# Second MLP: the up products of two weight tiles by one step of Strassen's method over chunks of 768 tokens

**Profile.** One profiled execution on the slowest core, in us unless ns is written; L12 is line 12 of the kernel. 1 busy time (PEld: TensorE's weight loads), 2 busy tenths in 40 slices (PEclk: granted clock), 3 DMA queues, 4 the chain that ended last, 5 costly groups with the idle time before them and its releaser, 6 DMA issues.

```text
span 1019.3 us, 17661 instructions
## 1 busy us (share of the span) xinstructions
PE 994.1 (98%) x7112; PEld 938.9 (92%) x7112; DVE 447.0 (44%) x874; ACT 388.2 (38%) x983; POOL 58.0 (6%) x72
## 2 busy tenths in 40 slices
PE   6699999999999999999999999999999999999998
PEld 5599999999999999999999999999999999999997
DVE  5688665656566565665455432112112112112111
ACT  4567454545545454545445422212212212212211
POOL 2100210002110011100000000000000000000000
PEclk9999999999999999999999999999999999999999
DMA  8355310112201113010154500100100100100000
GB/s 196 89 154 132 84 42 19 43 42 65 65 20 43 48 42 89 19 43 13 38 152 125 170 4 1 62 1 1 62 1 1 62 2 1 62 1 1 32 1 32
DMA packets 99394, 52.48 MB, mean 51 GB/s; under 512 B 60944, under 2 KB 93424, under 8 KB 99312
## 3 DMA queue, kind: packets, MB, share of 16 engines
q1 hardware_dynamic: 98272, 51.06, 17.8%
q10 hardware_dynamic: 1040, 0.29, 0.1%
HBM read 41.89 MB, written 9.44 MB: 50 GB/s over the span
## 4 chain that ended last, share of the span: by engine, by line
PE 87%; ACT 5%; DVE 4%; issue 2%; DMA 1%; SPq 1%; POOL 0%; DVEq 0%; ACTq 0%
PE bank L634 30%; PE bank L604 17%; PE bank L590 17%; PE bank L645 14%; ACT sml L692 2%; PE bank L503 1%; PE bank L509 1%; PE bank L558 1%; PE bank L541 1%; PE bank L551 1%; DMA natk<-in_k 1%; ACT smp L683 1%; PE bank L483 1%; PE bank L527 1%; DVE wx L914 1%
## 5 line engine op out<-in xcount | busy, mean ns | idle before, releaser
L634 PE MATMUL bank<-x_hi,wx 128*128 128x384 f32 x1152 | 305.5, 336 | 1.7 <-DVE x_lo L924 1.7
L604 PE MATMUL bank<-g_hi,wx 128*128 128x288 f32 x1024 | 232.3, 302 | 0.3 <-DVE o_sb L942 0.3
L590 PE MATMUL bank<-wx 128*128 128x288 f32 x1536 | 230.3, 299 | 1.7 <-ACT relu L757 1.7
L590 PEld LDWEIGHTS bank<-wx 128*128 128x128 f32 x1536 | 211.4, 189 | 5.5 <-ACT relu L757 1.9
L634 PEld LDWEIGHTS bank<-x_hi,wx 128*128 128x128 f32 x1152 | 209.4, 188 | 6.6 <-issue 3.7
L634 PE MATMUL bank<-x_lo,wx 128*128 128x384 f32 x576 | 193.0, 335 | 0.0
L604 PEld LDWEIGHTS bank<-g_hi,wx 128*128 128x128 f32 x1024 | 171.5, 188 | 4.1 <-issue 0.5
L983 DVE TENSOR_TENSOR prod<-bank,a_sb 128x384 f32<-128x384 f32 x72 | 40.1, 557 | 301.1 <-PE bank L634 284.8
L604 PE MATMUL bank<-g_lo,wx 128*128 128x288 f32 x512 | 151.6, 296 | 0.0
L645 PE MATMUL bank<-wx,p_hi 128*128 128x512 f32 x432 | 134.4, 392 | 0.0
L757 ACT ACTIVATE relu<-bank 128x288 f32<-128x288 f32 x128 | 52.4, 409 | 154.1 <-PE bank L590 153.9
(11 more groups left out here) (61 smaller groups left out, 826.3 us busy)
## 6 DMA issues: line engine op xcount, KB each, us to landing
vnat<-in_v SPq DMA_DIRECT2D x32, 144.0 KB
o_transposed<-o_sb SPq DMA_DIRECT2D x8, 576.0 KB, 3.2
o_raw<-o_transposed SPq DMA_DIRECT2D x6, 768.0 KB, 4.6
out<-y SPq DMA_DIRECT2D x18, 256.0 KB, 2.3
natq<-in_q SPq DMA_DIRECT2D x63, 72.0 KB, 2.1
natk<-in_k SPq DMA_DIRECT2D x31, 144.0 KB, 2.8
vwin<-in_v SPq DMA_DIRECT2D x64, 51.0 KB
raw<-in_moe_w_a SPq DMA_DIRECT2D x12, 256.0 KB, 3.0
```

Of the source, the lines that this page charges most:

```text
L590: mm = nc.tensor.matmul(HB[:, 0:HALF], wi(w, kd, f), xs(x, c % 2)[:, kd], start=(kd == 0 and j == 0), stop=(kd == KD - 1 and j == 2))
L604: mm = nc.tensor.matmul(ACC[o][:, 0:HALF], wo(w, f, o), g[:, slot % GB, :], start=(f == 0 and j == 0), stop=(f == F1 - 1 and j == 2))
L634: mm = nc.tensor.matmul(dst[:, 0:CH2], wab(w, f, j * KD + kd), x[:, kd, :], start=(kd == 0 and m == 0), stop=(kd == KD - 1 and m == 2))
```

**Timings so far.**

- median of 3 runs: 1023.5 us (1020.17 to 1023.71)
- profiled execution, its own time: 1021.06 us
- span of its trace: 1019.3 us
- TensorE busy, matmuls: 994.1 us, 98% of the span
- VectorE busy: 447.0 us, 44%
- ScalarE busy: 388.2 us, 38%
- GpSimd busy: 58.0 us, 6%
- up matmuls of the second MLP (L634): 1152 + 576
- down matmuls of the second MLP (L645): 432 + 216
- granted TensorE clock, mean: 0.998
- HBM read, written: 41.89 MB, 9.44 MB

**Reference program.**

```python
def reference(q, k, v, ...):
    attn_out = _attn_ref(q, k, v)                 # 4 batches, 8 heads, 576 tokens, 64 per head
    x = attn_out.transpose(0, 2, 1, 3).reshape(2304, 512)
    h = np.maximum(x @ w_in, 0.0)                 # 512 x 2048
    x = (s * (h * h) + b) @ w_out                 # 2048 x 512
    a = x @ w_a                                   # 512 x 1536
    b = x @ w_b                                   # 512 x 1536
    return (a * b) @ w2                           # 1536 x 512
```

**Modification.** The chunk becomes 768 tokens (3 chunks, 36 steps). A step takes the two weight tiles (512 inputs by 128 units each) as a 2 by 2 matrix of blocks and the 768 tokens as another (two halves of the inputs, two halves of 384 tokens), and forms the four result blocks from seven block products in place of eight. A block product is six matmuls of 384 columns, so a step has 42 up matmuls and 18 down matmuls of 512 columns.

- Sums and differences of weight blocks (s1 to s4) and of token blocks (t1 to t4) are made by GpSimd; each operand is then split into high and low parts by ScalarE and VectorE. A prepared weight block is 4608 columns in place of 1536, for each of the two parts, so it no longer stays in SBUF: three are held (WB), and every chunk loads and prepares all 12 again.
- The products go to two banks, X (products 0, 2, 4, 5) and Y (1, 3, 6). Between them the partial sums are read: ScalarE copies X after products 0, 2 and 4, VectorE adds a copy to Y after products 1, 3 and 6, and multiplies the result blocks.
- Six of the eight banks hold the output tiles. The down matmuls of one step are woven between the products of the next, so they lag one step.
- The output copies, three at a time through the same three buffers, and the splits of the next chunk's token blocks are woven into the last and the first step of a chunk.

The diff, cut to its core:

```diff
 GB = 3
-CH2 = 384
+
+
+
+CH2 = 768
+HC = CH2 // 2
+KH = KD // 2
 NC2 = T // CH2
 TT = CH2 // P
+LEFT = KH * P
+PRODUCTS = ("a11", "b11"), ("a12", "b21"), ("s2", "t2"), ("s1", "t1"), ("s3", "t3"), ("a22", "t4"), ("s4", "b22")
+N7 = len(PRODUCTS)
+LEFT_AT = {"a11": 0, "a12": 1, "a22": 2, "s1": 3, "s2": 4, "s3": 5, "s4": 6}
+PIECES = 3
 BLK1 = KD * P + DM
-BLK2 = 2 * KD * P + DM
+BLK2 = N7 * LEFT + DM
+PIECE = BLK2 // PIECES
+RIGHT = KH * HC
 W1 = 2 * BLK1 * F1
 XS = 2 * KD * HALF
-RB = 3
+RB = 2
+WB = 3
 STAGES = 3
-EARLY2 = 6
+STEPS = NC2 * F2
...
+            def load_block2(n):
+                f = n % F2
+                past(sp, w2_lo, PIECES * (n - RB + 1))
+                for w, at, kd in ((w_b, 0, 0), (w_a, LEFT, 0), (w_a, 2 * LEFT, KH), (w_b, 3 * LEFT, KH)):
+                    src = w.rearrange("(k p) f -> p k f", p=P)[:, kd:kd + KH, f * P:(f + 1) * P]
+                    sp.dma_start(raw[:, n % RB, at:at + LEFT].rearrange("p (k c) -> p k c", k=KH), src)\
+                      .then_inc(raw_in[n % RB], 16)
+                sp.dma_start(raw[:, n % RB, LEFT + N7 * LEFT:], w2[f * P:(f + 1) * P, :]).then_inc(raw_in[n % RB], 16)
+
+            def load_o(c):
+                past(sp, x2l, N7 * c)
+                if c > 0:
+                    sp.wait_ge(o_stored, 16 * NCH)
+                for h in range(2):
+                    at = c * CH2 + h * HC
+                    src = o_dram.rearrange("(k p) t -> p k t", p=P)[:, :, at:at + HC]
+                    sp.dma_start(o_raw[:, h], src).then_inc(oraw_in, 16)
...
-            A_BANK, B_BANK = bank[:, 0], bank[:, 1]
-
-            def up_2(c, f):
-                if c == 0:
-                    pe.wait_ge(w2_hi, f + 1)
-                    pe.wait_ge(w2_lo, f + 1)
-                for j, dst in enumerate((A_BANK, B_BANK)):
-                    past(pe, (a_ready, pr_ready)[j], F2 * c + f)
-                    for kd in range(KD):
-                        if f == 0 and j == 0:
-                            pe.wait_ge(x2h, KD * c + kd + 1)
-                            pe.wait_ge(x2l, KD * c + kd + 1)
-                        for m, (w, x) in enumerate(((HI, x2_hi), (HI, x2_lo), (LO, x2_hi))):
-                            mm = nc.tensor.matmul(dst[:, 0:CH2], wab(w, f, j * KD + kd), x[:, kd, :],
-                                                  start=(kd == 0 and m == 0), stop=(kd == KD - 1 and m == 2))
-                    mm.then_inc((a_done, b_done)[j], 1)
-
-            def down_2_tile(c, f, tt):
+            def product(n, i):
+                c, f = divmod(n, F2)
+                a, b_ = PRODUCTS[i]
+                if i == 0:
+                    past(pe, pr1_ready, n)
+                elif i == 1:
+                    past(pe, c12_ready, n)
+                elif i == 2:
+                    pe.wait_ge(p1_taken, n + 1)
+                elif i == 3:
+                    pe.wait_ge(c11_ready, n + 1)
+                elif i == 4:
+                    pe.wait_ge(u2_taken, n + 1)
+                elif i == 5:
+                    pe.wait_ge(u3_taken, n + 1)
+                else:
+                    pe.wait_ge(c22_ready, n + 1)
+                pe.wait_ge(w2_lo, PIECES * n + LEFT_AT[a] * LEFT // PIECE + 1)
+                if f == 0:
+                    pe.wait_ge(x2l, N7 * c + i + 1)
+
+                dst = X_BANK if i in (0, 2, 4, 5) else Y_BANK
+                opens = i in (0, 1, 3)
+                for kd in range(KH):
+                    for m, (w, x) in enumerate(((HI, HI), (HI, LO), (LO, HI))):
+                        mm = nc.tensor.matmul(dst, left(w, n, a, kd), right(x, i)[:, kd * HC:(kd + 1) * HC],
+                                              start=(opens and kd == 0 and m == 0),
+                                              stop=(kd == KH - 1 and m == 2), skip_group_check=not opens)
+                mm.then_inc(up_done, 1)
+
+            def down_2(n, tt):
+                c, f = divmod(n, F2)
+                if tt % 3 == 0:
+                    pe.wait_ge(pl_ready, 2 * n + tt // 3 + 1)
                 if f == 0 and c == 0:
                     pe.wait_ge(acc_taken, KD // 2 * NCH)
                     pe.wait_ge(acc_taken_v, KD // 2 * NCH)
                 elif f == 0:
                     pe.wait_ge(y_ready, TT * (c - 1) + tt + 1)
+                at = tt % 3 * P
                 for m, (w, x) in enumerate(((HI, p_hi), (LO, p_hi), (HI, p_lo))):
-                    mm = nc.tensor.matmul(ACC[tt], x[:, f % GB, tt * P:(tt + 1) * P], rows2(w, f),
+                    mm = nc.tensor.matmul(ACC2[tt], x[:, n % 2, tt // 3, at:at + P], rows2(w, n),
                                           start=(f == 0 and m == 0), stop=(f == F2 - 1 and m == 2))
-                return mm
-
-            def down_2(c, f):
-                pe.wait_ge(pl_ready, F2 * c + f + 1)
-                for tt in range(TT):
-                    mm = down_2_tile(c, f, tt)
-                    if f == F2 - 1:
-                        mm.then_inc(y_done, 1)
-                    elif tt == TT - 1:
-                        mm.then_inc(p_used, 1)
-
-            for step in range(NC2 * F2):
-                up_2(*divmod(step, F2))
-                if step >= 2:
-                    down_2(*divmod(step - 2, F2))
-            down_2(NC2 - 1, F2 - 2)
-            down_2(NC2 - 1, F2 - 1)
+                if f == F2 - 1:
+                    mm.then_inc(y_done, 1)
+                elif tt == TT - 1:
+                    mm.then_inc(p_used, 1)
+
+            for n in range(STEPS):
+                for i in range(N7):
+                    product(n, i)
+                    if n > 0:
+                        for tt in ((0,), (1,), (2,), (3,), (4, 5), (), ())[i]:
+                            down_2(n - 1, tt)
+            for tt in range(TT):
+                down_2(STEPS - 1, tt)
...
-            def split_w2_hi(f):
-                act.wait_ge(g_used, F1 * (NCH - 1) + last_under(f) + 1)
-                act.wait_ge(raw_in[f % RB], 48 * (f // RB + 1))
-                nc.scalar.activation(block2(HI, f), raw[:, f % RB], ACT.Copy).then_inc(w2_hi, 1)
-
-            def split_o_hi(c, kd):
-                act.wait_ge(oraw_in, 16 * c + 16)
-                past(act, b_done, F2 * c)
-                nc.scalar.activation(x2_hi[:, kd], o_raw[:, kd], ACT.Copy).then_inc(x2h, 1)
+            def p_free(n):
+
+                c, f = divmod(n, F2)
+                if f == F2 - 1:
+                    act.wait_ge(y_done, TT * (c + 1))
+                else:
+                    act.wait_ge(p_used, (F2 - 1) * c + f + 1)
+
+            def split_w2_hi(n, i):
+                act.wait_ge(raw_in[n % RB], 80 * (n // RB + 1))
+                if i > 0:
+                    act.wait_ge(s_ready, 4 * n + 2 + i)
+                if n < WB:
+                    act.wait_ge(g_used, F1 * (NCH - 1) + blocks_above(W1 - (n + 1) * 2 * BLK2))
+                elif i == PIECES - 1:
+                    p_free(n - WB)
+                else:
+                    act.wait_ge(up_done, N7 * (n - WB + 1))
+                nc.scalar.activation(piece2(HI, n, i), raw[:, n % RB, LEFT + i * PIECE:LEFT + (i + 1) * PIECE], ACT.Copy)\
+                  .then_inc(w2_hi, 1)
+
+            def split_right_hi(c, j):
+                name = PRODUCTS[j][1]
+                if name[0] == "b":
+                    act.wait_ge(oraw_in, 32 * (c + 1))
+                else:
+                    act.wait_ge(t_ready, 4 * c + {"t1": 1, "t3": 2, "t2": 3, "t4": 4}[name])
+                if c == 0:
+                    act.wait_ge(g_used, F1 * (NCH - 1) + blocks_above(RIGHT0 - (j + 1) * 2 * RIGHT))
+                else:
+                    act.wait_ge(up_done, N7 * (F2 * c - 1) + j + 1)
+                nc.scalar.activation(right(HI, j), right_raw(name), ACT.Copy).then_inc(x2h, 1)
...
+            def take_y(c, tt):
+                act.wait_ge(y_done, TT * c + tt + 1)
+                past(act, y_stored[tt % 3], 16 * (2 * c + tt // 3))
+                nc.scalar.activation(y[:, tt % 3, :], ACC2[tt], ACT.Copy).then_inc(y_ready, 1)
+
+            for n in range(STEPS):
+                c, f = divmod(n, F2)
+                renew = f == F2 - 1 and c + 1 < NC2
+                over = f == 0 and c > 0
+                act.wait_ge(up_done, N7 * n + 1)
+                past(act, c11_ready, n)
+                nc.scalar.activation(p1_sb, X_BANK, ACT.Copy).then_inc(p1_taken, 1)
+                if renew:
+                    split_right_hi(c + 1, 0)
+                if over:
+                    split_right_hi(c, 4)
+                if n + 1 < STEPS:
+                    split_w2_hi(n + 1, 2)
+                if renew:
+                    split_right_hi(c + 1, 1)
+                if over:
+                    split_right_hi(c, 5)
+                act.wait_ge(up_done, N7 * n + 3)
+                past(act, c12_ready, n)
+                nc.scalar.activation(u2_sb, X_BANK, ACT.Copy).then_inc(u2_taken, 1)
+                if renew:
```

(181 more changed lines are left out.)

62 lines of the change are left out of this document (29 added, 33 removed).

**Effect.** The edit saved 2.4% of the run time.

| | before | after |
|---|---|---|
| median | 1021.84 us (4 runs) | 996.91 us (996.47 to 1000.65, 4 runs) |
| ratio to before | | 0.9762, 95% interval 0.9744 to 0.9779 |
| span of the profiled execution | 1019.3 us | 994.9 us |
| stretch from the first up matmul of the second MLP to the last end of a down matmul | 562.0 to 1016.1, 454.1 us | 562.2 to 990.7, 428.5 us |
| from there to the end of the span | 3.2 us | 4.2 us |

The change makes the kernel 2.4% faster. All of it comes out of the second MLP: 25.6 us between its first and its last matmul, of which 1.0 us are lost again behind it and 0.2 us ahead of it.

The account below looks back on a forecast made before the run. TensorE was taken to bound the second MLP. 1023.5 - 37.6 (matmuls) + 7 (tightest link) + 9 (turns) + 2 (start and end) = 1003.9 us, put at 1002 because some waits overlap; range 988 to 1018 us.

Parts of the forecast that it names:

- What the matmuls give: Second MLP on TensorE: fewer up matmuls, 0.174 us each, save 1.05 us a step, 37.6 us over 36 steps.
- The bare step: Second MLP: 42 up matmuls, 7.31 us, and 18 down, 4.16 us, make a new step 11.47 us against 12.52 for two old.
- The tightest link: First down tile of a step waits for the low part of block product 5's result: 0.2 us a step, 7 us in all.
- GpSimd "should fit": Second MLP: weight sums on GpSimd and loads of 768 KB a step should fit in 11.5 us; no cost given.
- The turns of a chunk: ScalarE's seven more splits and six output copies delay the copy product 5 waits for: 9 us for both turns.
- Start and end: Less lag at the start and at the end of the second MLP costs 2 us.
- The strongest way to slower: Preparing a weight block outlasts a TensorE step: steps of 13 us and more, 1045 us; slower by over 0.5% had chance 0.07.

**Why the prediction was right, and where its steps were not.**

The forecast was 1002 us with a range of 988 to 1018, faster with a chance of 0.88; measured were 996.91 us, 2.4% faster. The direction and the size are right. The main cause is the one named: TensorE bounds the second MLP, and 216 of its matmuls, 37.6 us, were taken out; with their number put back the kernel takes 1027.42 us, about the time of before. Of the 37.6 us some 25 arrive; the largest loss, 8.55 us, is one that the forecast did not have.

- **What the matmuls give.** The forecast counted 42 up matmuls of 384 columns in place of 48 per 768 tokens, 0.174 us each, 1.05 us a step and 37.6 us in all. With the last block product made twice, and so with the matmul count of before, the ordinary step went from 11.53 to 12.59 us, 1.06 us, and the kernel took 1027.42 us, 1.0037 times the time of before. The term was right.
- **The bare step.** Forecast 11.47 us, measured 11.53 us wherever nothing collided. Over 36 steps that is 2 us. It is not the link of the next point: with the last block product made twice, and so a microsecond more ahead of the down tile, the step was 12.59 us against 12.52 us worked out in the same way.
- **The tightest link.** The forecast named the low split of the product behind block product 5 as the link that the first down tile waits for, and gave it 0.2 us a step, 7 us in all, for the lag and the weight load. The place was right and so, by luck, is the sum. The reason was wrong. Alone the link costs nothing beyond the bare step: the slack is simply used up. What costs is that the split, 0.56 us long alone, took 0.78 us in the mean and up to 1.83 us when GpSimd was in one of its sums. With the later sums left out it took 0.56 us in every step, and the 35 step lengths together fell from 414.81 to 406.26 us. The collision costs 8.55 us: 6.4 us in ordinary steps, 1.1 us at the turns, and 1.05 us in the second and third step, where it was the long token sums that held up VectorE's splits of the weights, and so an addition that a block product waits for.
- **GpSimd "should fit".** This is the step that failed. It was judged by time: four sums take 2.9 us of an 11.5 us step, and the load is there early enough. Both are so. But GpSimd holds VectorE up while both read SBUF, and the load happened to arrive so that in most steps the sums started up to 1.6 us ahead of the product on VectorE and ran into the split behind it. In 23 of 36 steps the split took more than 0.6 us. An engine with much idle time was taken for one that costs nothing.
- **The turns of a chunk.** Forecast 9 us for both, from ScalarE filled with seven splits and six copies. Measured 3.6 us in the changed kernel (steps of 12.20, 12.78, 12.11 and 12.64 us against 11.53), and 2.5 us with the sums left out, so 1.1 us of it are the collision. The term was about three times too large. The copy that product 5 waits for, forecast 1.5 to 3 us late, held up the weight load behind it by no more than 0.37 and 0.36 us, once at each turn. The wide splits follow each other every 0.73 us on ScalarE and not every 0.8. What the forecast did not have is that the fourth output copy waits about 2 us for the store of its buffer with the high split of the product right behind it, and that the last two copies hold up ScalarE's copy of block product 0. With the token splits left out as well the turns cost 1.05 us, and the only waits of TensorE there are for that copy of product 0, 0.69 us of the weight load at each turn.
- **Start and end.** Forecast 2 us. Measured: the second MLP starts 0.2 us later (from run to run of the changed kernels it starts between 561.1 and 563.3 us), its last tiles wait 0.76 us for the split, and the end behind the last matmul is 1.0 us longer, with the last three output copies waiting 1.18 us for stores of their buffers. Together 2.0 us.
- **What was left out of the sum.** The kernel before had waits of its own that the change took away: from one product on VectorE to the next 6.83 us in place of 6.26 us at each of its five turns, 2.9 us. So the sum of the forecast, 1003.9 us, was too high by these 2.9 us, by 6.5 us at the turns without the collision, and by 1.7 us because the kernel before now has 1021.84 us for 1023.5, and too low by 3.6 us, as the collision and the bare step cost 10.6 us where 7 were given for the link. That gives 996.4 us; 996.91 were measured. That the forecast came out within about 5 us is in part luck: its errors have both signs.

The accounts nearly close on the spans, 1019.3 and 994.9 us. 37.6 us of matmuls and 2.9 us of old turns are gained; 2.1 (bare step), 8.55 (collision), 2.7 (turns and crumbs), 0.8 (last split), 1.0 (end) and 0.2 (start) are lost. That leaves 25.1 us, and the spans differ by 24.4 us; 0.7 us stay unplaced.

The Trainium skill, page "SBUF — State Buffer", section "Who interferes with whom", says that a VectorE instruction with two SBUF inputs contends with a GpSimd instruction that reads SBUF, not with one that only writes it, and that one with at most one SBUF input, outside the two-port modes, does not. This case agrees on all three: the split with two SBUF inputs grew from 0.56 us to 0.78 us in the mean with the sums, stayed at 0.56 us with memsets in their place, and the multiplication with one input in PSUM stayed at 557 ns with the sums.

The strongest way to slower named in the forecast, that preparing a weight block takes longer than a step, did not occur: GpSimd was idle for 283 us of the 435, waiting for loads, and VectorE's and ScalarE's splits waited for no sum in an ordinary step.

**What to carry to other kernels.**

Work given to an idle engine is free only if it does not slow the engine that carries the critical link; ask for every pair of GpSimd and VectorE instructions whether both read SBUF, and where in the step they meet. Shifting such work by one wait is cheap (here the step lengths fell by 4.1 us of the 8.55), but it must land where VectorE has idle time in every kind of step, the turns too. Taking matmuls out of a kernel that TensorE bounds gives their full distance only while the shortest chain through the other engines still has slack; here six matmuls fewer used it up, so every delay on that chain came back one to one.

**What the runs showed of the hardware.**

- Where a GpSimd sum is under way, the VectorE instruction with two SBUF inputs does not run at a lower rate; its timing is that of waiting for the sum to end. In all 23 steps in which the split of 384 columns took more than 0.6 us, it ended 0.41 or 0.42 us behind the end of the one sum that it met, whether it took 0.61 or 1.83 us. In the longest case it met a sum of 768 columns, which ended at 738.20 us (L1119 is the split, L1176 a token sum, L1163 a weight sum):

```profile
736.79 1.83 DVE L1119 TENSOR_TENSOR wx<-prod,wx 128x384 fp32r<-128x384 f32 x1 [0.59 <-ACT wx L938]
```

```profile
733.73 4.47 POOL L1176 TENSOR_TENSOR t_raw<-o_raw,t_raw 128x768 f32<-128x768 f32 x2
738.15 3.85 POOL L1163 TENSOR_TENSOR raw<-raw 128x256 f32<-128x256 f32 x4
```

- It holds the other way round too. A weight sum that began inside such a split ended 0.59 or 0.60 us behind the split's end, as the one from 570.75 to 571.87 us beside the split from 570.72 to 571.27: 1.13 us in place of 0.74. The Trainium skill, "SBUF — State Buffer", section "SBUF: two separate sides", says that who starts first gets the shared ports for the whole instruction and the other blocks; these pairs agree with it.
- In a row of splits of 768 columns against a row of sums, each split took 1.49 us (0.95 alone) and four sums 4.99 us (2.94 where only narrow instructions stood beside them).
